# Weight splits and sums placed anew in a fused attention, gated layer and four-expert kernel

### What is the reference?

```python
# 1: attention, 2 batches x 8 heads, 768 tokens, head_dim 64; keys outside the query's bucket are masked
mask = q_bucket[:, :, :, None] == k_bucket[:, :, None, :]
scores = np.where(mask, 0.125 * np.matmul(q, k.transpose(0, 1, 3, 2)), -1e9)
attn = exp(scores - max); attn = attn / (sum + 1e-9)
x = (attn @ v).transpose(0, 2, 1, 3).reshape(1536, 512)
# 2: a gated layer; w1, w2: 512x1024, w3: 1024x1024, w_out: 1024x512
x = ((x @ w1) * (x @ w2) @ w3) @ w_out
# 3: four experts, weighted by domain_probs; w1[e]: 512x1024, w2[e]: 1024x512
for e in range(4):
    out += p[:, e:e + 1] * (np.maximum(x @ w1[e], 0.0) @ w2[e])
```

### What was edited?

The high and low parts of a round's four w2 pieces were made one in each of the four steps; now pieces 0 and 1 are made in step 1 and pieces 2 and 3 in step 2. GpSimd makes the sums of a gate weight three steps ahead and behind the step's own sums, where it made them two steps ahead and before them. The splits of a unit's hidden values (`hid_hi`, `hid_lo`) go from the end of the unit to the middle of the next unit's first step. At the end of the attention the splits of the first two gate weights stand in other places, and the last product with V is written to the bank `ps_prep`.

```diff
+    V2_IN_STEP = ((), (0, 1), (2, 3), ())
@@ gpsimd, after the attention
             for g in range(SLOTS):
                 combine_gate(g)
             for hf in range(2):
                 x_scale(PAIRS - 1, hf)
+            combine_gate(SLOTS)
@@ gpsimd, gates(b)
-                    combine_gate(a + SLOTS)
                     sum_kept(a, 0)
                     ...
                     last_quarter(a, a22)
-                    combine_gate(a + 1 + SLOTS)
+                    combine_gate(a + RAWS)
                     sum_kept(a + 1, 1)
                     ...
                     last_quarter(a + 1, c22)
                     pool.wait_ge(c22_done, a + 2)
                     nc.gpsimd.tensor_tensor(c22[:, :], c22[:, :], a22[:, :], ALU.mult).then_inc(ab22_done, 1)
+                    combine_gate(a + 1 + RAWS)
@@ gpsimd, expert
-                        split_v2(ROUNDS * e + h, j)
+                        for p in V2_IN_STEP[j]:
+                            split_v2(ROUNDS * e + h, p)
@@ scalar, o_lower and attention
-            def o_lower(n):
+            def o_lower(n, bank):
                 act.wait_ge(pv_mm, n + 1)
-                nc.scalar.copy(o_low[:, :], ps_o[DH:P, 0:HALF]).then_inc(o_low_done, 1)
+                nc.scalar.copy(o_low[:, :], bank[DH:P, 0:HALF]).then_inc(o_low_done, 1)
@@
-                            gate_high(g, 0, 4, 3)
-                            gate_high(g, 4, 7, 4)
+                            gate_high(0, *((0, 4, 3), (4, 7, 4))[part])
@@
                     exp(0, 5)
-                    first_weights(0)
                     copy(2, 2)
                     lower(-1, 1)
                     pT_high(6 * m + 3, 3)
+                    first_weights(0)
                     copy(2, 3)
                     pT_high(6 * m + 4, 4)
                     exp(1, 0)
                     rec_copy(m, first and s == 0)
+                    first_weights(1)
                     pT_high(6 * m + 5, 5)
                     exp(1, 1)
-                    first_weights(1)
                     exp(1, 2)
@@ scalar, after the attention
-            o_lower(2 * HEADS - 2)
-            o_lower(2 * HEADS - 1)
+            gate_high(1, 0, 4, 3)
+            o_lower(2 * HEADS - 2, ps_o)
+            gate_high(1, 4, 7, 4)
+            act.wait_ge(o_full_done, 2 * HEADS - 1)
+            o_lower(2 * HEADS - 1, ps_prep)
@@ scalar, gates(b); hid_high(i) holds the four copies to hid_hi of unit i, with their waits
                     keep(a, 0)
+                    if i:
+                        hid_high(i - 1)
                     next_gate_first(a)
                     ...
                     keep(a + 1, 1)
                     next_gate_first(a + 1)
-                    for n, (src, ft, cols) in enumerate(...):
-                        ...
-                        nc.scalar.copy(hid_hi[:, ft, cols], src[:, :]).then_inc(hid_hi_done, 1)
                     next_gate_rest(a + 1)
+                hid_high(FG - 1)
@@ scalar, expert
-                        high_v2(r, j)
+                        for p in V2_IN_STEP[j]:
+                            high_v2(r, p)
@@ vector, attention; gate_low takes the parts that it makes
                     reciprocals(m, first and s == 0)
+                    pT_low(6 * m + 4, 4)
                     if last and s == 1:
-                        gate_low(0)
-                    pT_low(6 * m + 4, 4)
+                        gate_low(0, (1,))
@@ vector, after the attention
-            o_sum(2 * HEADS - 2, PAIRS - 1, 1, 0, False)
+            gate_low(0, (2,))
+            o_sum(2 * HEADS - 2, PAIRS - 1, 1, 0, ps_o)
             gate_low(1)
-            o_sum(2 * HEADS - 1, PAIRS - 1, 1, 1, False)
+            o_sum(2 * HEADS - 1, PAIRS - 1, 1, 1, ps_prep)
@@ vector, gates(b); hid_low(i) holds the four subtractions of unit i, with their waits
                     sum_u(a, 0)
                     sum_c21(a, 0, a21)
+                    if i:
+                        hid_low(i - 1)
                     ...
                     nc.vector.tensor_tensor(c12[:, :], c12[:, :], a12[:, :], ALU.mult).then_inc(ab_done, 1)
-                    for n, (src, ft, cols) in enumerate(...):
-                        ...
                     gate_low(a + 1 + SLOTS)
+                hid_low(FG - 1)
@@ tensor; multiply_pv takes the bank that it writes, ps_o if none is given
             attention(PAIRS - 1, False, True)
-            multiply_pv(HEADS - 1, 1, 1, 0, TILES, False)
+
+            pe.wait_ge(prep_coded, 3 * HEADS)
+            multiply_pv(HEADS - 1, 1, 1, 0, TILES, True, ps_prep)
@@ tensor, gates(b)
                     elif s:
                         pe.wait_ge(o_full_done, 2 * HEADS)
-                        pe.wait_ge(prep_coded, 3 * HEADS)
```

More of the change, by code:

```diff
@@ L730, in lower, with first_weights @@
                         if not (first and s + ahead < 0):
-                            o_lower(2 * (m + ahead) + hf)
-                    def first_weights(g):
+                            o_lower(2 * (m + ahead) + hf, ps_o)
+                    def first_weights(part):
                         if last and s == 1:
-                            if g == 0:
+                            if part == 0:
                                 act.wait_ge(prep_mm, GROUPS * (HEADS - 1) + 4)
@@ L807, in gates, with hid_high @@
             def gates(b):
+                def hid_high(i):
+                    unit = FG * b + i
+                    if b and i == 0:
+                        act.wait_ge(y_mm, 2 * DK * b)
+                    for n, (src, ft, cols) in enumerate(((c21, i, t1), (c22, i + FG, t1), (a11, i, t0), (c12, i + FG, t0))):
+                        if src is c22:
+                            act.wait_ge(ab22_done, unit + 1)
+                        else:
+                            act.wait_ge(ab_done, 3 * unit + n + 1 - (n > 1))
+                        nc.scalar.copy(hid_hi[:, ft, cols], src[:, :]).then_inc(hid_hi_done, 1)
                 for i in range(FG):
@@ L998, in pT_low, with o_sum, gate_low @@
                                         ALU.subtract).then_inc(pT_lo_done, 1)
-            def o_sum(n, i, s, hf, first):
+            def o_sum(n, i, s, hf, bank):
                 dve.wait_ge(o_low_done, n + 1)
                 nc.vector.tensor_tensor(x_raw_f[s * DH:(s + 1) * DH, bass.ds(i * S + hf * HALF, HALF)],
-                                        ps_o[0:DH, 0:HALF], o_low[:, :], ALU.add).then_inc(o_full_done, 1)
-            def gate_low(g):
+                                        bank[0:DH, 0:HALF], o_low[:, :], ALU.add).then_inc(o_full_done, 1)
+            def gate_low(g, parts=(1, 2)):
                 if g < GATE_ALL:
-                    for part, lo, hi in ((1, 0, 4), (2, 4, 7)):
+                    for part in parts:
+                        lo, hi = (0, 4) if part == 1 else (4, 7)
                         dve.wait_ge(w_hi_done, 2 * g + part)
@@ L1027, in add_parts @@
                         if not (first and s + ahead < 0):
-                            o_sum(2 * (m + ahead) + hf, i + (s + ahead) // 2, (s + ahead) % 2, hf, first)
+                            o_sum(2 * (m + ahead) + hf, i + (s + ahead) // 2, (s + ahead) % 2, hf, ps_o)
                     encode(1, 5)
@@ L1128, in gates, with hid_low @@
             def gates(b):
+                def hid_low(i):
+                    unit = FG * b + i
+                    for n, (src, ft, cols) in enumerate(((c21, i, t1), (c22, i + FG, t1), (a11, i, t0), (c12, i + FG, t0))):
+                        dve.wait_ge(hid_hi_done, 4 * unit + n + 1)
+                        nc.vector.tensor_tensor(hid_lo[:, ft, cols], src[:, :], hid_hi[:, ft, cols].bitcast(F32),
+                                                ALU.subtract).then_inc(hid_lo_done, 1)
                 for i in range(FG):
@@ L1370, in transpose_exps, with multiply_pv @@
                 last.then_inc(pT_mm, 1)
-            def multiply_pv(m, s, hf, lo, hi, first):
+            def multiply_pv(m, s, hf, lo, hi, first, bank=ps_o):
                 if lo == 0:
@@ L1380, in multiply_pv @@
                 for kt in range(lo, hi):
-                    nc.tensor.matmul(ps_o[:, 0:HALF], v_parts[s][:, kt, :], pT_hi[hf][:, kt, :],
+                    nc.tensor.matmul(bank[:, 0:HALF], v_parts[s][:, kt, :], pT_hi[hf][:, kt, :],
                                      start=kt == 0, stop=False)
-                    last = nc.tensor.matmul(ps_o[:, 0:HALF], v_parts[s][:, kt, :], pT_lo[hf][:, kt, :],
+                    last = nc.tensor.matmul(bank[:, 0:HALF], v_parts[s][:, kt, :], pT_lo[hf][:, kt, :],
                                             start=False, stop=kt == TILES - 1)
```

### Where does the old version spend its time?

How to read it: one execution, slowest core, us unless ns; L and a number is a source line. 1 busy time by engine, 2 the same in 40 slices (tenths; PEclk the granted TensorE clock), 3 DMA queues, 4 the chain that set the end, 5 groups by cost and what they waited for, 6 DMA issues and landing times.

```text
span 1039.9 us, 15946 instructions
## 1 busy us (share of the span) xinstructions
PE 995.7 (96%) x5520; PEld 924.4 (89%) x5520; DVE 622.3 (60%) x965; ACT 465.2 (45%) x871; POOL 392.0 (38%) x412
## 2 busy tenths in 40 slices
PE   7989999999988999999999999999999999999998
PEld 6879999999987989999998888989889798897987
DVE  5348988999885897296955344453444534444342
ACT  4238878877875454354543141331404214042230
POOL 4021424385353883375345051341513315043230
PEclk9999999999999999999999999999999999999999
DMA  6323343333232211010110110101101011010102
GB/s 233 92 69 99 88 118 92 91 100 112 76 87 69 61 51 52 21 41 5 38 62 21 41 41 1 61 21 42 41 1 61 20 40 40 2 59 20 40 2 119
DMA packets 56813, 60.58 MB, mean 58 GB/s; under 512 B 5600, under 2 KB 44736, under 8 KB 56768
## 3 DMA queue, kind: packets, MB, share of 16 engines
q1 hardware_dynamic: 56768, 60.00, 19.0%
HBM read 44.20 MB, written 3.19 MB: 46 GB/s over the span
## 4 chain that ended last, share of the span: by engine, by line
PE 54%; POOL 4%; DVE 4%; ACT 2%; issue 2%; POOLq 0%; DVEq 0%; ACTq 0%
PE ps L286 18%; PE ps L287 18%; PE ps L288 18%; DVE w_lo L1010 1%; DVE hid_lo L1246 1%; POOL v_lo L629 1%; POOL c L607 1%; DVE hid_lo L1152 1%; POOL w_raw L563 1%; POOL c L623 1%; ACT hid_hi L826 0%; POOL v_sum L601 0%; DVE c L1120 0%; ACT w_hi L714 0%; DVE c L1125 0%
## 5 line engine op out<-in xcount | busy, mean ns | idle before, releaser
L1259 DVE SCALAR_TENSOR_TENSOR acc<-ps,gate,acc 128x512 f32<-128x512 f32 x96 | 72.1, 751 | 162.2 <-PE ps L288 162.2
L286 PE MATMUL ps<-v_hi,hid_hi 128*128 128x512 f32 x384 | 150.5, 392 | 12.5 <-POOL v_lo L629 12.5
L797 ACT COPY kept<-ps 128x384 f32<-128x384 f32 x144 | 65.0, 479 | 201.0 <-PE ps L288 201.0
L601 POOL TENSOR_TENSOR v_sum<-kept,kept 128x384 f32<-128x384 f32 x48 | 52.8, 1101 | 261.9 <-ACT kept L797 261.8
L288 PE MATMUL ps<-v_hi,hid_lo 128*128 128x512 f32 x384 | 149.8, 390 | 0.0
L287 PE MATMUL ps<-v_lo,hid_hi 128*128 128x512 f32 x384 | 149.6, 390 | 0.0
L977 DVE TENSOR_SCALAR_CACHE_REDUCE expo<-ps 128x768 f32<-128x768 f32 x96 | 91.6, 955 | 24.8 <-PE ps L1354 24.8
L286 PEld LDWEIGHTS ps<-v_hi,hid_hi 128*128 128x128 f32 x384 | 72.1, 188 | 30.4 <-POOL v_lo L629 16.0
L688 ACT ACTIVATE expo<-expo,neg_max 128x768 f32<-128x768 f32 x96 | 90.2, 940 | 8.2 <-DVE expo L977 6.7
L995 DVE TENSOR_TENSOR pT_lo<-ps,pT_hi 128x768 fp32r<-128x768 f32 x96 | 90.3, 946 | 0.8 <-ACT pT_hi L696 0.8
L1114 DVE TENSOR_TENSOR u_sum<-ps,kept 128x384 f32<-128x384 f32 x48 | 26.6, 555 | 103.4 <-PE ps L288 103.4
(11 more groups left out here) (158 smaller groups left out, 2512.3 us busy)
## 6 DMA issues: line engine op xcount, KB each, us to landing
w_raw<-in_moe_w SPq DMA_DIRECT2D x64, 128.0 KB, 2.4
e_raw<-in_moe_w SPq DMA_DIRECT2D x64, 128.0 KB, 2.3
v_raw<-in_moe_w SPq DMA_DIRECT2D x32, 256.0 KB, 3.1
w_raw<-in_moe_w SPq DMA_DIRECT2D x8, 512.0 KB, 4.0
raw_q<-in_q SPq DMA_DIRECT2D x16, 192.0 KB, 2.9
raw_k<-in_k SPq DMA_DIRECT2D x16, 192.0 KB, 2.8
raw_v<-in_v SPq DMA_DIRECT2D x16, 192.0 KB, 2.7
q_main<-q_cross SPq DMA_DIRECT2D x16, 192.0 KB, 2.7
```

Of the source, the lines that this page charges most:

```text
L286: nc.tensor.matmul(out_ps, lhs_hi, rhs_hi, start=start, stop=False, skip_group_check=onto)
L601: nc.gpsimd.tensor_tensor(v_sum[:, :], kept[s][1][:, :], kept[s][2][:, :], ALU.add).then_inc(v_done, 1)
L797: nc.scalar.copy(kept[s][n][:, :], ps[4 * s + n][:, 0:HALF]).then_inc(kept_done, 1)
L1259: nc.vector.scalar_tensor_tensor(acc[:, t, :], ps[4 * ((h + t // 4) % 2) + t % 4], gate_f[:, bass.ds(t * E + e, 1)], acc[:, t, :], ALU.mul ...
```

### What were the times without the change?

| | |
|---|---|
| median of 3 runs | 1041.83 us (1041.64 to 1041.9) |
| profiled execution, its own time | 1041.71 us |
| its span in the trace | 1039.9 us |
| mean granted TensorE clock | 0.996 |
| PE busy | 995.7 us (96%) |
| PEld (weight loads) busy | 924.4 us (89%) |
| DVE busy | 622.3 us (60%) |
| ACT busy | 465.2 us (45%) |
| POOL busy | 392.0 us (38%) |
| chain that ended last | PE 54%, POOL 4%, DVE 4%, ACT 2%, issue 2% of the span |

### What did the forecast say?

TensorE, 96% busy, bounds the kernel, so only its idle time and low-clock loss can return. Experts 9.5, end of the attention 3.5 and gated layer 7 sum to 20 us, so 1021.8 us, range 1016.5 to 1029.

### What happened to the run time?

The kernel now needs 2.3% less time.

The kernel after takes 1017.5 us (median of 4 runs, 1016.7 to 1018.3) beside 1041.9 us for the kernel before: the ratio is 0.9767 (95% interval 0.9750 to 0.9784), 24.3 us less. The profiled execution took 1016.71 us, with a span of 1014.8 us and a granted clock of 1.0. All 5520 matmuls are still there; TensorE's share rose from 96% to 98%.

What follows compares the result with a forecast made beforehand.

Steps and rivals of the forecast that it cites:

- The experts: In 8 rounds TensorE's waits at the first token tile, 12.5 us, should vanish; less 3 us charged, net 9.5 us.
- The price: Doubled splits in steps 2 and 3 push step 3's second `kept` copy about 1.3 us back; 3 us charged for 8 rounds.
- The end of the attention: Both waits for VectorE's output sums, 3.8 us, go; 1.3 us idle remains; 1.5 us of low clock returns: 3.5 us.
- The low clock: At the end of the attention, behind the second wait for output sums, it cost 1.5 us, expected to be regained.
- The gated layer: Waits for `kept`, 6.4 us in three, and about 1.9 us of clock loss in gates(0) shrink: 7 us of 8.3.
- a loop: Gated layer: ScalarE waits for GpSimd's product, which stands behind the weight sums; the new order breaks it; 6.4 us of waits.
- VectorE's load: Gated layer: VectorE is 43.0 of 48 us busy, so some waits may stay: 7 us of 8.3 gained.
- The strongest way to a slower time: Doubled splits delay `kept`; TensorE waits over 2 us in every round's step 3 and at the gates' VectorE: about 1046 us.

### Why was the prediction right, point by point?

The prediction gave 1021.8 us with a range of 1016.5 to 1029; measured were 1017.5 us, near the range's lower end. Its three terms, 9.5 us for the experts, 3.5 for the end of the attention and 7 for the gated layer, all came out larger in the traces: 12.7, 4.2 and 7.4 us. The main cause is the one it named. **Half of the gain comes from the w2 splits:** with them alone moved to the middle steps the kernel took 1029.5 us beside 1041.7 (12.2 us less), because TensorE no longer waits at each of the 8 rounds' first token tile for the fourth piece. The rest comes from the hidden splits' new place in the gated layer and from the end of the attention.

**The experts, forecast 9.5 us, measured 12.2 to 12.7.** The mechanism was right and both terms were mis-sized. The gain was taken from the row of the wait, 12.5 us in eight. The trace of before shows in one round 2.33 us between the starts of matmuls that stand two places apart, where 0.46 are due: 1.87 us there, and 14.7 us over the eight rounds (1.79 to 1.89 each), since a matmul's record (0.39 us) is longer than the distance of two starts (0.23) and the first matmul after a wait delays the next. By the Trainium skill, "TensorE: Matmul & The Clock Gate", Part 2, the drain of one matmul is hidden behind the next in a stream and exposed for a lone one. The trace agrees with that in kind: an uninterrupted stream shows only the 0.23 us.

The price was foreseen in its place, and by its mechanism. In each step ScalarE copies three banks to `kept` before TensorE may add the last three of the seven products onto them. These copies start 1.93 us ahead of the fifth product in the last step of a round before, and 0.75 us ahead of its due time after: 1.2 us later, where 1.3 were forecast. The cost was charged at 3 us (0.3 to 0.4 per round); from start to start the fifth product is late by 0.25 to 0.33 us, 2.2 us in all. With one piece less on ScalarE just ahead of that step this loss is gone and the experts took 2.2 us less, twice (499.0 against 496.8 and 496.7 us). So 14.7 - 2.2 = 12.5 us of the 12.7 seen are accounted for. With all four pieces put there the kernel took 3.2 us more.

**The end of the attention, forecast 3.5 us, measured 4.2 us at the gated layer's start.** The forecast's own terms, 3.8 us of waits less 1.3 that remain and 1.5 of low clock, add up to 4.0; the 3.5 had no reason beside them. From start to start the traces give 1.7 us for the first wait, which all but goes, 1.0 for the second, which shrinks, and 1.6 for the clock. What remains is the last split's wait, forecast at 1.3 us and 1.1 in the trace. The low clock was rightly seen as a part of the price. Timeline of the kernel before (start us, us):

```profile
323.58 0.34 PE L1383 MATMUL ps<-pT_lo,v_parts 128*128 128x384 f32 x1
326.05 0.66 PE L1381 MATMUL ps<-pT_hi,v_parts 128*128 128x384 f32 x1 [2.13 <-DVE x_raw L1003]
326.50 0.52 PE L1383 MATMUL ps<-pT_lo,v_parts 128*128 128x384 f32 x1
326.82 0.52 PE L1381 MATMUL ps<-pT_hi,v_parts 128*128 128x384 f32 x1
```

TensorE idles for 2.1 us ahead of the last PV product, and then its matmuls start 0.32 us apart instead of 0.175, 384 columns at 1.2 GHz and not at 2.4, for some 3.3 us. The Trainium skill ("TensorE: Matmul & The Clock Gate", Part 1) says that the gate's default is the lower of two levels, 1.2 GHz, and that activity releases it to 2.4; the trace agrees in that the starts of these matmuls stand 0.32 us apart behind the idle time and 0.175 us apart before it. With the last PV product alone put back in its old bank the idle was 2.54 us, the granted clock 0.66 over the next 5 us, and the kernel 2.8 us slower.

What the prediction missed is that this gain depends on another part. With the end of the attention alone changed the kernel was only 2.6 us faster: the gated layer started 4.2 us sooner against the attention's first PV product, but its first batch took 65.7 us instead of 64.0, with four waits for `kept` in the whole layer, 8.0 us in all, instead of three of 6.4. Two copies that were late by 0.3 us in the batch before now cost 1.7 and 2.3 us, against which the clock's fall of 1.6 us is missing there. With the two other parts in place the same change is worth 5.5 us.

**The gated layer, forecast 7 us, measured 7.4 in the traces of before and after, and with its part alone 6.6 in the medians (5.9 in the trace).** The size was right and half of the reason was wrong, so part of the hit is luck: both moves were made at once, and the one that counts was among them. The prediction had a loop, in which ScalarE waits for GpSimd's product and that product stands behind GpSimd's weight sums, broken by the new order as a whole. With the weight sums alone put back the kernel took 1017.8 us, no more than with them moved. With the hidden splits alone put back it took 1026.2 us: ScalarE again stood 3.25 us for GpSimd's product and made the next step's three `kept` copies late. The gated layer then took 65.3 and 129.7 us (to the end of its first batch of gates, and from there to the experts), where behind the same attention it took 65.7 and 129.7 with both in their old places, and 60.6 and 126.4 with both moved. So the hidden splits' place is the cause, and the sums' place next to no part of it (0.3 us at most). The high splits on ScalarE and the low ones on VectorE were only moved together, so their shares are not known. The waits that stay, 1.4 us, agree with the expectation that VectorE's load would leave some: it is busy 47.2 of 48 us in the first batch. That VectorE causes them wasn't tested.

**The strongest way to a slower time**, `kept` copies so late that TensorE waits over 2 us a round, did not come about: 0.25 to 0.33 us at the place named. Left open is what makes those two copies of the first batch of gates later when only the attention's end is changed; the traces show where the 1.7 us are lost, but no run took the reason apart.

### What carries over to other kernels?

Price a wait of TensorE by the distance of the matmuls' starts across it, less what they take in a stream, not by the wait's row: here 1.84 us against 1.56 in the mean. In an engine's program put work that waits for a slow partner (here ScalarE's copies of a GpSimd product) behind the copies that TensorE needs next, and spread extra work over steps so that no copy reaches its deadline late; of several changes made together, put each back alone, since here one of four moved nothing and one was worth 2.6 us alone and 5.5 beside the others. When the large waits are gone, read the list again: its longest entry, 6.9 us of waits for a reciprocal of 0.2 us that stood behind a scaling of 1 us, gave 5.1 us for an exchange of two lines.

### What did the runs show of the hardware?

- After idle times of nearly the same length TensorE's clock fell in one place and not in another. In the kernel before the two waits of 2.1 us in the second batch of gates leave it at 1.00, while the one in the first batch has the clock at 0.66 and 0.77 in the 3 us stretches behind it. With the attention's end alone changed, the fall came in the second batch (0.73 from 460 to 465 us). Each fall cost about 1.6 us: 10 or 11 matmuls that start 0.32 us apart instead of 0.175. So a gap of 2 us is in this kernel a risk of about 1.6 us more, not a certainty; what decides it is not shown.
- VectorE's and GpSimd's operations stretch when they run together and VectorE reads both of its inputs from SBUF. VectorE's subtraction for three weight blocks took 0.95 us at the end of the attention with GpSimd idle and up to 1.78 us beside it. In the kernel after, the experts' subtraction for the hidden low parts took 0.56 us in the mean where GpSimd was idle (61 operations) and 0.86 us beside it (35, up to 1.35 us); GpSimd's sum of two weight blocks took 0.72 to 1.73 us. The Trainium skill ("SBUF — State Buffer", SBUF: two separate sides) says that the two share one pair of ports as an exclusive lock when VectorE reads two SBUF operands; the trace agrees in that one operation comes out longer by up to about the length of a partner's.
- VectorE's busy time rose from 622 to 638 us with the same 965 instructions, and most of that is these longer operations. With the w2 splits alone moved it was already 631.6 us: 35 of the 96 hidden subtractions of the experts then ran beside GpSimd instead of 8. With the gated layer's part alone it was 627.9 us; there the subtraction for four weight blocks took 1489 ns in the mean in the kernel before and 1636 in the kernel after, and that for three blocks 1309 and 1528.
